# Moving the blank rows, w_out and w_val behind attention's loads on the load queue

**Trace summary.** One profiled execution on the slowest core, in us unless ns is written; L12 is line 12 of the kernel. 1 busy time (PEld: TensorE's weight loads), 2 busy tenths in 40 slices (PEclk: granted clock), 3 DMA queues, 4 the chain that ended last, 5 costly groups with the idle time before them and its releaser, 6 DMA issues. The chain is left out here.

```text
span 524.9 us, 13345 instructions
## 1 busy us (share of the span) xinstructions
PE 509.0 (97%) x5386; PEld 432.3 (82%) x5386; DVE 300.2 (57%) x492; ACT 262.0 (50%) x450; POOL 220.7 (42%) x224
## 2 busy tenths in 40 slices
PE   7999999999999999999999999999999999999993
PEld 6898999999999999678887777888887778888872
DVE  4686878889976554287507568222374669322231
ACT  2565676676785331563626576222555668322330
POOL 3079999999999960436620001000110011100001
PEclk9999999999999999999999999999999999999997
DMA  8466474664510000006679498211382977111101
GB/s 283 152 212 204 136 228 160 201 195 143 176 57 1 1 1 0 1 1 197 245 261 302 154 343 325 83 40 40 98 302 46 353 271 280 41 40 45 54 21 44
DMA packets 31351, 75.34 MB, mean 144 GB/s; under 512 B 4159, under 2 KB 4415, under 8 KB 31296
## 3 DMA queue, kind: packets, MB, share of 16 engines
q1 hardware_dynamic: 25600, 60.37, 34.2%
q0 software_dynamic: 3104, 9.46, 4.7%
q10 hardware_dynamic: 2592, 4.74, 3.0%
HBM read 57.46 MB, written 17.55 MB: 143 GB/s over the span
## 5 line engine op out<-in xcount | busy, mean ns | idle before, releaser
L568 POOL TENSOR_TENSOR gate<-gate,tap 128x576 f32<-128x576 f32 x64 | 93.5, 1460 | 5.3
L612 POOL DMA_INDIRECT out_rows<-o_sb,meta_cur x18 | 19.1, 1064 | 145.4 <-DVE o_sb L1455 145.4
L1440 DVE TENSOR_TENSOR h_t<-pair_ps,h_t 128x512 fp32r<-128x512 f32 x36 | 24.9, 691 | 93.5 <-ACT h_t L1178 93.5
L662 PE MATMUL num_ps<-wts,y_t 128*128 128x512 f32 x144 | 59.5, 413 | 1.4 <-PEq L999 1.4
L662 PE MATMUL turn<-wts,h_t 128*128 128x512 f32 x144 | 60.0, 417 | 0.0
L1171 ACT ACTIVATE h_sb<-num_ps 128x512 f32<-128x512 f32 x36 | 21.6, 600 | 71.9 <-PE num_ps L664 71.9
L663 PE MATMUL turn<-wts,h_t 128*128 128x512 f32 x144 | 57.0, 396 | 0.0
L663 PE MATMUL num_ps<-wts,y_t 128*128 128x512 f32 x144 | 56.9, 395 | 0.0
L664 PE MATMUL num_ps<-wts,y_t 128*128 128x512 f32 x144 | 56.9, 395 | 0.0
L664 PE MATMUL turn<-wts,h_t 128*128 128x512 f32 x144 | 56.9, 395 | 0.0
L1214 DVE TENSOR_REDUCE absmax<-pair_ps 128x8 f32<-128x1024 f32 x31 | 38.0, 1224 | 28.5 <-PE pair_ps L671 28.4
(11 more groups left out here) (212 smaller groups left out, 1117.5 us busy)
## 6 DMA issues: line engine op xcount, KB each, us to landing
ring<-in_w SPq DMA_DIRECT2D x36, 512.0 KB, 6.4
stage<-in_w SPq DMA_DIRECT2D x28, 512.0 KB, 6.3
kq_t<-in_kq SPq DMA_DIRECT2D x15, 576.0 KB, 6.3
sorted_rows<-padrow SPq DMA_DIRECT2D x9, 771.0 KB, 5.5
v_sb<-in_v_aug SPq DMA_DIRECT2D x16, 325.0 KB, 3.2
ysl<-sorted_rows ACTq DMA_DIRECT2D x18, 257.0 KB, 2.7
wout_t<-in_w_out_t SPq DMA_DIRECT2D x1, 1024.0 KB, 8.7
wval_sb<-in_w_val SPq DMA_DIRECT2D x1, 1024.0 KB, 10.0
```

Source lines behind the costliest of these rows:

```text
L568: nc.gpsimd.tensor_tensor(g, g, tap[:, t % 2, :], ALU.add).then_inc(conv_step, 1)
L662: nc.tensor.matmul(dst, x[0], w[0], start=first, stop=False)
L1440: V.tensor_tensor(parts[1], proj_ps[half][:], parts[0].bitcast(F32), ALU.subtract).then_inc(ht_ok, 1)
```

**Starting point.**

| | before |
|---|---|
| time, median of 3 | 527.53 us (527.48 to 528.7) |
| profiled execution | 526.65 us |
| its span | 524.9 us |
| TensorE (PE) busy | 509.0 us, 97% |
| VectorE (DVE) busy | 300.2 us, 57% |
| ScalarE (ACT) busy | 262.0 us, 50% |
| GpSimd (POOL) busy | 220.7 us, 42% |
| DMA moved | 75.34 MB, mean 144 GB/s |
| granted TensorE clock, mean | 0.994 |

**Computes.**

```python
proj = q_or_k @ w_phi                       # 128 features
proj = proj - max(abs(proj))
phi = concat([exp(proj), exp(-proj)])
kv = phi(k).T @ v;  z = sum(phi(k))
x = (phi(q) @ kv) / (phi(q) @ z + 1e-6)     # heads side by side: 512 wide

gate = sigmoid(conv5(x, conv_w))            # causal, per channel
x = (gate * (x @ w_val)) @ w_out

logits = x @ w_gate
e = argmax(logits), or the expert of the token before if sigmoid(x @ w_local) >= 0.5
out = softmax(logits)[e] * (relu(x @ w1[e]) @ w2[e])
```

**Change tried.** On the load queue, w_val (1024 KB) goes from before the pairs' loads to behind those of pair 7. w_out (1024 KB), which stood behind pair 3's loads, and the ten writes of blank rows (771 KB each, the last 514 KB), which stood one behind each of the loads of pairs 4 to 13, go behind the loads of pair 15; the first four weight chunks are issued between w_out and the blank rows. The wait for padrow's making moves to just before the blank rows. Nothing else changes, on any engine.

```diff
         PADS = -(-(SLOTT + FEWT) // PADT)
-        assert 4 + PADS <= PAIRS
+        LATE_WVAL = 7
...
             sp.dma_start(conv_sb[:], conv_w).then_inc(convw_in, 16)
-            sp.dma_start(wval_sb[:], w_val.rearrange("(c p) n -> p c n", p=P)).then_inc(wval_in, 16)
-            sp.wait_ge(consts_made, 7)
...
             for n in range(2, PAIRS):
                 load_kq(Step(0, n), n % 2, True)
                 load_v(Step(0, n), n % 2, True)
-                if n == 3:
-                    sp.wait_ge(wog_made, 1)
-                    sp.dma_start(wout_sb[:], w_out.rearrange("(c p) n -> p c n", p=P)).then_inc(wout_in, 16)
-                if 0 <= n - 4 < PADS:
-                    at = slice((n - 4) * PADT, min((n - 3) * PADT, SLOTT + FEWT))
-                    sp.dma_start(slots[:, at, :],
-                                 padrow[:].unsqueeze(1).to_broadcast([P, at.stop - at.start, ROW])).then_inc(pad_out, 16)
+                if n == LATE_WVAL:
+                    sp.dma_start(wval_sb[:], w_val.rearrange("(c p) n -> p c n", p=P)).then_inc(wval_in, 16)
+            sp.wait_ge(wog_made, 1)
+            sp.dma_start(wout_sb[:], w_out.rearrange("(c p) n -> p c n", p=P)).then_inc(wout_in, 16)
+            for i in range(STAGES):
+                load_chunk(i)
+            sp.wait_ge(consts_made, 7)
+            for i in range(PADS):
+                at = slice(i * PADT, min((i + 1) * PADT, SLOTT + FEWT))
+                sp.dma_start(slots[:, at, :],
+                             padrow[:].unsqueeze(1).to_broadcast([P, at.stop - at.start, ROW])).then_inc(pad_out, 16)
...
-            for i in range(2 * CPU * E):
+            for i in range(STAGES, 2 * CPU * E):
                 if i == 2 * CPU:
                     load_first_rows()
```

**Predicted.** The prediction took TensorE to bound the kernel where the change acts. From 527.5 us it subtracted 0.7 us for the pause, giving about 526.8 us, with a range of 525.3 to 528.4 us.

**After the run.** The kernel needs nearly the same time, 0.44% less.

| | before | after |
|---|---|---|
| time, median of 20 runs each | 527.49 us (525.85 to 529.94) | 525.16 us (524.27 to 526.25) |
| profiled execution | 526.65 us | 524.68 us |
| its span | 524.9 us | 522.9 us |

The ratio is 0.9956 with a 95% interval of 0.9946 to 0.9966: 2.3 us faster, between 1.8 and 2.8. The prediction was 526.8 us with a range down to 525.3 us, so the direction was right and the size too small.

The account below looks back on a forecast made before the run.

Parts of the forecast that it names:

- The step that failed: Attention, 45 to 235 us: TensorE bounds it and no transfer holds it up, so removing load traffic cannot shorten attention.
- The term that was too small: Attention's loop, 43.82 us: the 1.14 us mid-burst pause, if an instruction fetch or held-up load, may go; about 0.7 us counted.
- Tenths of a us of similar pauses in the value stage: Value stage, whose DMA was empty: the moved blank rows could now cause pauses of tenths of a us there.
- The way to end slower: Scatter into the table: blank rows landing after 239 us hold it; 5 us late gives about 532 us; slower had chance 0.11.
- The estimate of 55 us for ten writes: Blank rows behind w_out and the chunks: ten writes at 5.5 us each without overlap, ending near 215 us.

**Why the prediction named the cause and missed the size.**

**What set the outcome.** The gain of 2.3 us (527.49 to 525.16 us, ratio 0.9956, interval 0.9946 to 0.9966) is almost wholly idle time of TensorE inside attention, where blocks of its own instructions came late over the DMA engines that the moved transfers were filling. From attention's first sums to the first product of the value stage TensorE took 144.41, 146.68 and 145.30 us in three traces of the kernel before, 145.5 us in the mean, and 143.06 and 143.05 us in two traces of the kernel after: 2.4 us less, which accounts for the measured gain. No trace of an unchanged TensorE program differs by over 0.4 us behind that point.

**The step that failed: no transfer holds TensorE up, so moving the traffic cannot shorten attention as a whole.** It was drawn from TensorE's 105.00 busy us in the 105 us from 45 us on, and it holds for that one trace and that stretch alone. A second trace of the kernel before had 0.84 us idle at 110 us and 0.51 us of waiting for a pair's load at 17.8 us, a third had 0.2 us at 55 us. The kernel before scatters from 525.85 to 529.94 us in 20 runs, the kernel after from 524.27 to 526.25 us. The trace that the prediction read, 526.65 us, was itself 0.9 us below the median that it was forecasting from.

**The term that was too small: 0.7 us for the pause of 1.14 us at 43.8 us, if it is a fetch of instructions or a load held up by the traffic.** The first of these two mechanisms was right. The pause goes whole: pair 3 takes 9.16 us instead of 10.52, that is 1.36 us, and in two further traces of the kernel before 1.62 and 1.61 us. The rest, about 0.9 us of the 2.4, is what the first trace of before did not have, in the main later pauses of the same kind; the one wait for a load is 0.2 us of it in the mean. That the pause is code is shown in two ways. With ten small matmuls put into idle time ahead of attention's loop and no transfer touched, the pause moved back by 18 matmuls in TensorE's order of work, to a point with no semaphore. And the profile's instruction queue shows a 16 KB block moved at 41.3 to 41.7 us in all five traces with the whole pause, at 40.5 us in the one with a pause of 0.2 us, and at 40.1 us or earlier in the ten without it. Each time there was a pause, TensorE went on 1.2 to 1.4 us after that block had landed. The Trainium skill, page "Runtime: NRT & Kernel Launch", section "Instruction fetch mechanics", says that each engine's sequencer fetches its next 16 KiB block over a DMA queue of its own while it runs the current one, at a cost "mostly hidden". The trace agrees on the block (39 packets, 0.64 MB) and not on the hiding: under this traffic it cost 1.4 to 1.6 us at one boundary.

**The moved transfers were taken as all alike.** They are not. w_val's place is worth nothing: with it alone put back the kernel took 525.18 us, with it alone moved 527.83 us. w_out queued at 26.8 us made the fourth block of TensorE's code late (33.6 instead of 30.3 us), and the first write of blank rows, at 35.9 us, the fifth, the one that TensorE waits for at 43 us. Taking away either one removes all or most of the pause: the kernel took 525.87 us with w_out alone moved, and 526.13 us with the blank rows only starting two pairs later and no byte less in attention; with w_out moved and only that first write left, 0.20 us of the pause remained. Putting both back into the kernel after, two of twelve transfers, gave 528.31 us.

**Tenths of a us of similar pauses in the value stage, named and left out of the sum.** There were none in the two traces of the kernel after, in the value stage or at the end of attention just ahead of it. That depends on what stands in the queue when attention's last block of code is fetched. With the blank rows alone moved, issued from 137 us on, a pause of 1.31 us came up at 156 us and left a gain of 0.8 us, not resolved from zero (ratio 0.9989, interval 0.9972 to 1.0005). With w_out and the weight chunks ahead of them there was none. How much of that is the order is not settled: with w_out ahead and the chunks behind the pause was 0.27 us, with the chunks ahead and w_out early 0.63 us.

**The way to end slower: the blank rows land too late for the scatter, 5 us late, 532 us.** They were far from it. The estimate of 55 us for ten writes was itself far too long: w_out, the chunks and the blank rows, 10525 KB issued from 136 us on, had drained by about 169 us, and the scatter began at 237 us.

**What stays open.** Why a block is late under one write of 771 KB (40.5 us) and less so under one write of 1542 KB (39.2 us), or with all ten writes in place and w_out moved (38.8 us), was not found; each is one trace. The wait is not in proportion to what is queued ahead. The pause near 110 us was seen in one of three traces of the kernel before and, smaller and behind the same matmul, in the trace with w_out alone moved; both times its block came late. How often it comes is not known, so the split of the gain between the two kinds of pause rests on three traces.

**What to carry to other kernels.**

An idle time marked "issue" in the middle of a burst of matmuls is worth an entry in the sum at its full size: look in the instruction queue's line when the blocks of code are moved, and keep large transfers that nobody needs yet out of the stretches in which unrolled code or a loop's first pass runs. Such pauses vary from one execution to the next, so compare the profiled execution with the median before taking "always busy" from one trace. Moving a transfer can move the pause too, unless it goes to where code is used slowly. The value stage runs 153 matmuls in 20 us, attention 420 to 460, and with the blank rows held until the value stage the kernel took 525.11 us, with no pause.

**What the runs showed of the hardware that was not expected.**

Where a loop's code begins can cost far more than the pause itself. With ten small matmuls ahead of attention's loop, in time in which TensorE was idle anyway, the kernel before took 543.59 us, in one execution, instead of 527.5 us: the loop's second pass fetched its code again, 7 blocks from 58 to 100 us instead of 2, with idle times of 6.47 and 2.82 us. The same ten matmuls in the kernel after took 526.06 us, also in one execution, with one block in that stretch and no pause in attention. So it is the shifted code and the traffic together; what decides whether the second pass finds its code was not tested further. The Trainium skill, page "Runtime: NRT & Kernel Launch", section "Instruction fetch mechanics", says that a taken branch whose target is not in the current window of two blocks forces a fetch before execution goes on. That fits the 6.47 us at the loop's second pass (67.47 us), but by such a window the second pass would fetch in the kernel after too, where only one block was moved in those 42 us. The same section gives TensorE's instruction memory as 128 KiB, eight such blocks, which the second pass of the kernel after agrees with better.
